# FFN1's seven products chained in two PSUM banks, with ScalarE copies between them, and its four output blocks handled one at a time

## The chip, the cores and the metric

The kernel is a hand-scheduled Bass program on one core of a Trainium2 chip. Five instruction streams (TensorE, ScalarE, VectorE, GpSimd, SyncE) run side by side and meet only at semaphores. The metric is the device time of one launch in microseconds, lower is better; the times are medians of several executions.

## The reference, cut to what matters

```
# q, k, v: (2, 6016, 256); w_in: (256, 2048); w_out: (2048, 256), all fp32
qn = q / (norm(q, axis=1) + 1e-6);  kn = k / (norm(k, axis=1) + 1e-6)
s = kn.transpose(0, 2, 1) @ qn / tau           # 256 x 256 per batch
a = softmax(s)
x = (v @ a).reshape(12032, 256)
h = x @ w_in                                   # FFN1
g = h * sigmoid(h)                             # silu
out = g @ w_out                                # FFN2
```

## The kernel before, in words

**Attention.** The first 96 us read q and k, sum the 256 x 256 scores on TensorE and form the softmax. The probabilities are multiplied into w_in (eight `fold` groups per batch, `fold(b, n)`, six matmuls each), so that x never exists: FFN1 is v times a folded weight matrix. Every fp32 operand of a fast matmul is split in two fp32r parts, a high one by a ScalarE copy (it rounds) and a low one by a VectorE subtraction; one product is then three matmuls, high by high, high by low, low by high.

**FFN.** The tokens are handled in 12 steps (`ALL`; six per batch), five of 2 x 512 tokens and one of 2 x 448 (`NARROW`) per batch, so steps 5 and 11 are the narrow ones. In each step a loop runs over 8 pairs of blocks of d_ff, so there are 96 pairs. For one pair, FFN1 is a 2 x 2 block product by a Strassen-Winograd scheme: seven products P1 to P7 instead of eight, of seven factors made from the weights (A11, A12, A22, S1 to S4) and seven made from the tokens. With U1 = P1 + P6, the four blocks of h are

```
c11 = P1 + P2      c12 = U1 + P5 + P3      c22 = U1 + P5 + P7      c21 = U1 + P7 + P4
```

Each block gets silu, is split in a high and a low part, and enters FFN2, which sums over all pairs of a step in the four banks of `ps_o` (two column halves by two token halves). FFN2 of a pair is done while FFN1 of the next pair runs. A pair is thus 7 products and 8 output parts, 15 groups of three matmuls, 45 matmuls.

**Who adds.** Before, P1, P6, P5, P7 have a bank of `ps_h` each (`BANK_P1` and so on). TensorE adds P2 onto P1, P3 onto P5 and P4 onto P7; VectorE does the rest in five additions per pair (L956, L960, L963, L978, L980). ScalarE copies P1 out (L728). The blocks go in couples: c22 and c11 lie in `h_a`, c12 and c21 in `h_b`; c22 and c11 get silu singly (L747, L750) and one rounding of 1024 columns (L754), c12 and c21 one silu (L760) and one rounding (L705) of 1024 columns, and each couple one subtraction of 1024 columns on VectorE (L982, L949).

**Order of the work.** Each engine does its instructions in the order of the code; there is no planner. TensorE does P1, P6, P5, P7, then the four output parts of couple a, then P2, P3, P4, then the four parts of couple b. Steps 1 to 4 and 7 to 10 run in hardware loops of two steps; the other four are written out.

**Side jobs.** During a step the tokens of the next step are summed, rounded and split (`sum_t123`, `round_t12`, `round_v`, `round_t34` and their VectorE halves, one of them in each of the pairs 2 to 6). In step 0 `round_a(0, pair + 1)` and `split_a` make the weight factors of the next pair. In steps 5 and 6, at the eight pairs numbered by `reload_at`, `round_a(1, old)` makes the factors of the second batch; it is two ScalarE copies of 384 and 512 columns, which stand after the last silu of the pair. After pair 0 of each step `copy_out` takes the results of the step before out of `ps_o`.

**Opening.** Pair 0 of step 0 has no outputs of an earlier pair; in their place TensorE does the eight folds of the second batch, whose first needs `probs_split`, a VectorE subtraction (L883), for the second time.

Of the kernel before, what the change touches and what calls it, by code (L numbers as in the profile page):

```python
# [37 lines left out]
BANK_P1, BANK_P6, BANK_P5, BANK_P7 = range(4)  # L38


def channel_attention_ffn(nc, q, k, v_t, tau, w_in, w_out, out_t):
# [36 lines left out]
    with ExitStack() as ctx:  # L78
# [60 lines left out]
        h_a = sb("h_a", [P, 2, TOK])  # L139
        h_b = sb("h_b", [P, 2, TOK])  # L140
        g_hi_a = sb("g_hi_a", [P, 2, TOK], F32R)
        g_lo_a = sb("g_lo_a", [P, 2, TOK], F32R)
        g_hi_b = sb("g_hi_b", [P, 2, TOK], F32R)
        g_lo_b = sb("g_lo_b", [P, 2, TOK], F32R)
# [132 lines left out]
        def _(sp):  # L277
# [43 lines left out]
            for step in range(ALL - 1):  # L321

                n = tokens_of(step)[1]
                for late, t in enumerate((1, 0)):
                    sp.wait_ge(out_copied, 2 * step + late + 3)
# [5 lines left out]
            for late, t in enumerate((1, 0)):  # L331
                last = out_half(ALL - 1, t)
                sp.wait_ge(last_copied_dve, late + 1)
                sp.dma_start(last[:, 0, :], out_sb[:, t, 0, 0:NARROW]).then_inc(out_stored, 16)
                if late == 0:
                    sp.wait_ge(last_copied_act, 1)
                    sp.dma_start(last[:, 1, :], out_sb[:, t, 1, 0:NARROW]).then_inc(out_stored, 16)

            sp.wait_ge(out_stored, 32 * ALL + 64)
# [87 lines left out]
        def _(pe):  # L427
# [63 lines left out]
            def product(pair, par, n, bank, a, t, start, stop):  # L491
                w_hi, w_lo = a_hi(pair)[:, a, :], a_lo(pair)[:, a, :]
                x_hi, x_lo = b_hi[par][:, t, 0:n], b_lo[par][:, t, 0:n]
                nc.tensor.matmul(ps_h[:, bank, 0:n], w_hi, x_hi, start=start, stop=False, skip_group_check=True)  # L494
                nc.tensor.matmul(ps_h[:, bank, 0:n], w_hi, x_lo, start=False, stop=False, skip_group_check=True)  # L495
                return nc.tensor.matmul(ps_h[:, bank, 0:n], w_lo, x_hi, start=False, stop=stop,  # L496
                                        skip_group_check=True)

            def first_products(n, pair, par, tok, folded=False):

                pe.wait_ge(silu_11, n + 1)
                if folded:
                    pe.wait_ge(wp_copied, FOLDS - 3)
# [557 lines left out]
```

## Time and profile before

| | |
|---|---|
| median of 3 runs | 1074.42 us (1074.38 to 1074.58) |
| profiled execution, first to last instruction | 1072.1 us |
| TensorE matmul busy | 1067.7 us, 4848 matmuls |
| weight loads busy | 902.5 us |
| VectorE busy | 730.0 us, 68% |
| ScalarE busy | 633.9 us, 59% |
| granted TensorE clock | 1.000 |

The profiled execution is known by its span only; the median of the runs is 2.3 us above it, which is what lies around the first and the last instruction. Busy time counts the instructions themselves. TensorE's matmuls overlap: each shows as some 0.39 us although a new one starts every 0.23 us, so its rate is read from start to start. ScalarE and VectorE also start an instruction up to 0.1 us before the one ahead of it has ended.

### The profile page before, as it was taken

The numbers are of one execution on the slowest core, as the hardware profiler recorded it, in microseconds if no ns is written. First come the engines' busy times: TensorE is split into PE (matmuls) and PEld (weight loads), VectorE is DVE, ScalarE is ACT, GpSimd is POOL, SyncE is SP. The second block draws the span as 40 slices with busy tenths as digits, with TensorE's granted clock in tenths as the row PEclk, the third lists the DMA queues.
The fourth block names the chain that finished last, engine by engine and source line by source line (L and its number), as shares of the span: only waits on it lengthen the run. The fifth ranks groups of instructions, "written<-read, shape, count | busy, mean of one in ns | idle before, by whom it ended". The sixth has DMA issues, their size and how long they took to land.

```text
span 1072.1 us, 13055 instructions
## 1 busy us (share of the span) xinstructions
PE 1067.7 (100%) x4848; PEld 902.5 (84%) x4848; DVE 730.0 (68%) x941; ACT 633.9 (59%) x789; POOL 62.0 (6%) x33
## 2 busy tenths in 40 slices
PE   9999999999999999999999999999999999999998
PEld 8988888888888888888999888888888888888998
DVE  6889787567566566566788776667567566566665
ACT  7998665555555555555666655555555555555554
POOL 3792000000000000000000000000000000000000
PEclk9999999999999999999999999999999999999999
DMA  9991000200200200200200200200200200200100
GB/s 358 397 362 40 1 1 1 79 1 1 79 1 0 78 0 0 73 0 0 79 1 1 74 1 1 79 1 1 79 1 1 78 0 0 73 0 0 40 1 35
DMA packets 26365, 54.08 MB, mean 50 GB/s; under 512 B 2512, under 2 KB 6864, under 8 KB 26320
## 3 DMA queue, kind: packets, MB, share of 16 engines
q1 hardware_dynamic: 25888, 52.86, 13.5%
q8 instruction: 27, 0.44, 0.2%
q10 hardware_dynamic: 432, 0.62, 0.2%
q14 instruction: 18, 0.15, 0.0%
HBM read 41.16 MB, written 12.32 MB: 50 GB/s over the span
## 4 chain that ended last, share of the span: by engine, by line
PE 99%; DMA 0%; SPq 0%; ACT 0%; issue 0%
PE ps_o L530 16%; PE ps_o L531 16%; PE ps_o L529 16%; PE ps_h L496 14%; PE ps_h L495 14%; PE ps_h L494 14%; PE ps_o L434 5%; PE ps_o L449 1%; PE ps_o L456 1%; DMA qk<-k_dram 0%; PE ps_h L486 0%; PE ps_h L488 0%; PE ps_h L487 0%; PE ps_o L487 0%; PE ps_o L486 0%; PE ps_o L488 0%
## 5 line engine op out<-in xcount | busy, mean ns | idle before, releaser
L496 PE MATMUL ps_h<-b_hi,a_lo_rest 128*128 128x512 f32 (+1 forms) x504 | 194.1, 385 | 0.0
L495 PE MATMUL ps_h<-b_lo,a_hi_rest 128*128 128x512 f32 (+1 forms) x504 | 194.1, 385 | 0.0
L494 PE MATMUL ps_h<-b_hi,a_hi_rest 128*128 128x512 f32 (+1 forms) x504 | 194.0, 385 | 0.0
L978 DVE TENSOR_TENSOR h_b<-ps_h,u 128x512 f32<-128x512 f32 x96 | 66.4, 692 | 162.2 <-PE ps_h L496 162.1
L956 DVE TENSOR_TENSOR u<-ps_h,u 128x512 f32<-128x512 f32 x96 | 66.4, 692 | 142.4 <-PE ps_h L496 91.2
L750 ACT ACTIVATE h_a<-ps_h 128x512 f32<-128x512 f32 x96 | 57.4, 598 | 162.6 <-PE ps_h L496 162.6
L530 PE MATMUL ps_o<-g_lo_a,wo_hi 128*128 128x512 f32 (+1 forms) x384 | 147.9, 385 | 0.0
L529 PE MATMUL ps_o<-g_hi_b,wo_hi 128*128 128x512 f32 (+1 forms) x384 | 147.9, 385 | 0.0
L531 PE MATMUL ps_o<-g_hi_b,wo_lo 128*128 128x512 f32 (+1 forms) x384 | 147.9, 385 | 0.0
L529 PE MATMUL ps_o<-g_hi_a,wo_hi 128*128 128x512 f32 (+1 forms) x384 | 147.9, 385 | 0.0
L530 PE MATMUL ps_o<-g_lo_b,wo_hi 128*128 128x512 f32 (+1 forms) x384 | 147.8, 385 | 0.0
L531 PE MATMUL ps_o<-g_hi_a,wo_lo 128*128 128x512 f32 (+1 forms) x384 | 147.8, 385 | 0.0
L760 ACT ACTIVATE h_b<-h_b 128x1024 f32<-128x1024 f32 x96 | 102.0, 1063 | 42.5 <-DVE h_b L980 42.5
L728 ACT ACTIVATE u<-ps_h 128x512 f32<-128x512 f32 x96 | 57.3, 597 | 115.9 <-PE ps_h L496 115.8
L982 DVE TENSOR_TENSOR g_lo_a<-h_a,g_hi_a 128x1024 fp32r<-128x1024 f32 x96 | 116.8, 1217 | 1.6 <-ACT g_hi_a L754 1.6
L949 DVE TENSOR_TENSOR g_lo_b<-h_b,g_hi_b 128x1024 fp32r<-128x1024 f32 x95 | 115.4, 1215 | 0.0
L747 ACT ACTIVATE h_a<-h_a 128x512 f32<-128x512 f32 x96 | 60.8, 633 | 90.7 <-DVE h_a L963 90.6
L494 PEld LDWEIGHTS ps_h<-b_hi,a_hi_rest 128*128 128x128 f32 x504 | 94.6, 188 | 17.6
L495 PEld LDWEIGHTS ps_h<-b_lo,a_hi_rest 128*128 128x128 f32 x504 | 94.6, 188 | 17.6
L496 PEld LDWEIGHTS ps_h<-b_hi,a_lo_rest 128*128 128x128 f32 x504 | 94.6, 188 | 17.5
L754 ACT ACTIVATE g_hi_a<-h_a 128x1024 fp32r<-128x1024 f32 x96 | 101.9, 1062 | 4.6
L705 ACT ACTIVATE g_hi_b<-h_b 128x1024 fp32r<-128x1024 f32 x95 | 100.1, 1054 | 0.0
(138 smaller groups left out, 1602.1 us busy)
## 6 DMA issues: line engine op xcount, KB each, us to landing
v_raw<-v_t_dram SPq DMA_DIRECT2D x40, 256.0 KB, 3.7
out_t_dram<-v_raw SPq DMA_DIRECT2D x20, 512.0 KB, 3.2
qk<-q_dram SPq DMA_DIRECT2D x17, 384.0 KB, 10.8
qk<-k_dram SPq DMA_DIRECT2D x17, 384.0 KB, 11.8
wp_raw<-q_dram SPq DMA_DIRECT2D x7, 384.0 KB, 10.4
wp_raw<-k_dram SPq DMA_DIRECT2D x7, 384.0 KB, 11.8
w_in_raw<-w_in_dram SPq DMA_DIRECT2D x4, 512.0 KB, 11.8
wo_raw<-w_out_dram SPq DMA_DIRECT2D x4, 512.0 KB, 12.3
```

The source lines that it names most:

```text
L494: nc.tensor.matmul(ps_h[:, bank, 0:n], w_hi, x_hi, start=start, stop=False, skip_group_check=True)
L495: nc.tensor.matmul(ps_h[:, bank, 0:n], w_hi, x_lo, start=False, stop=False, skip_group_check=True)
L496: return nc.tensor.matmul(ps_h[:, bank, 0:n], w_lo, x_hi, start=False, stop=stop, skip_group_check=True)
L529: nc.tensor.matmul(out, wo_hi[:, block_, d], g_hi[:, i, 0:tok], start=start, stop=False)
L530: nc.tensor.matmul(out, wo_hi[:, block_, d], g_lo[:, i, 0:tok], start=False, stop=False)
L531: return nc.tensor.matmul(out, wo_lo[:, block_, d], g_hi[:, i, 0:tok], start=False, stop=stop)
L705: nc.scalar.activation(g_hi_b[:], h_b[:], ACT.Copy).then_inc(hi_b, 1)
L754: nc.scalar.activation(g_hi_a[:], h_a[:], ACT.Copy).then_inc(hi_a, 1)
L760: nc.scalar.activation(h_b[:], h_b[:], ACT.Silu).then_inc(silu_b, 1)
L949: nc.vector.tensor_tensor(g_lo_b[:], h_b[:], g_hi_b[:].bitcast(F32), ALU.subtract).then_inc(lo_b, 1)
L956: nc.vector.tensor_tensor(u[:], ps_h[:, BANK_P6, :], u[:], ALU.add).then_inc(u_made, 1)
L982: nc.vector.tensor_tensor(g_lo_a[:], h_a[:], g_hi_a[:].bitcast(F32), ALU.subtract).then_inc(lo_a, 1)
```

## The change

**What it does.** FFN1 now uses two banks, `BANK_X` and `BANK_Y`. P1 goes into X. ScalarE copies it to Y, from PSUM to PSUM (`seed_u1`). P6 is added in X, which then holds U1, and P2 in Y, which then holds c11. ScalarE copies U1 to `u` (`copy_u`); P5 is added in X; ScalarE copies that to `w` (`copy_w`); P3 is added in X, which then holds c12. P7 starts afresh in Y; VectorE adds `w` for c22 (`make_c22`); P4 is added in Y and VectorE adds `u` for c21 (`make_c21`). Two VectorE additions per pair are left of five, and ScalarE has three copies where it had one. The four blocks are no longer coupled: four silus, four roundings and four subtractions of 512 columns per pair, each with its own semaphores.

**Order on TensorE.** Called groups 0 to 14 of a pair in the text: P1, outputs of H12 and H22 (first column half), P6, P2, output H12 (second half), P5, output H22, P7, output H11, P3, output H21, P4, output H11, output H21. The outputs are those of the pair before. P1 waits for `silu_12`, P6 and P2 for `u1_seeded`, P5 for `u_copied`, P7 for `silu_11`, P3 for `w_copied`, P4 for `c22_made`, each output for the `lo` of its block.

In the diff below, the second `pair_step` is ScalarE's.

**Other edits.** The loops over steps are written out on all engines. The narrow steps now use 448 columns on ScalarE and VectorE as well (but P7 of the last narrow pair of the first batch has 512). The copies out of `ps_o` are four of 512 columns instead of two of 1024, in pairs 0 and 1, all by ScalarE but the last. The last output is stored by three DMAs where four were used. `round_t34`'s VectorE half and that of `round_t12` move by one pair.

```diff
-BANK_P1, BANK_P6, BANK_P5, BANK_P7 = range(4)
+BANK_X, BANK_Y = range(2)
+H11, H12, H21, H22 = range(4)
...
+            def p1(n, pair, par, tok):
+                if n:
+                    pe.wait_ge(silu_12, n)
+                else:
+                    pe.wait_ge(wp_copied, FOLDS // 2 + BANK_X + 1)
+                product(pair, par, tok, BANK_X, A11, B11, True).then_inc(p1_done, 1)
+
+            def p6(n, pair, par, tok):
+                pe.wait_ge(u1_seeded, n + 1)
+                product(pair, par, tok, BANK_X, S2, T2, False).then_inc(p6_done, 1)
...
+            def p5(n, pair, par, tok):
+                pe.wait_ge(u_copied, n + 1)
+                product(pair, par, tok, BANK_X, S1, T1, False).then_inc(p5_done, 1)
...
+                p1(n, pair, par, tok)
+                output(n - 1, 0, 0, H12)
+                output(n - 1, 1, 0, H22)
+                p6(n, pair, par, tok)
+                p2(n, pair, par, tok)
+                output(n - 1, 0, 1, H12)
+                p5(n, pair, par, tok)
+                output(n - 1, 1, 1, H22)
+                p7(n, pair, par, tok)
+                output(n - 1, 0, 0, H11)
+                p3(n, pair, par, tok)
+                output(n - 1, 1, 0, H21)
+                p4(n, pair, par, tok)
+                output(n - 1, 0, 1, H11)
+                output(n - 1, 1, 1, H21)
...
+            def opening_pair():
+                pe.wait_ge(v_split, 3)
+                pe.wait_ge(a_split, 1)
+                p1(0, 0, 0, TOK)
+                pe.wait_ge(probs_split, 2)
+                fold(1, 0)
+                fold(1, 1)
+                p6(0, 0, 0, TOK)
+                p2(0, 0, 0, TOK)
+                fold(1, 2)
+                p5(0, 0, 0, TOK)
+                fold(1, 3)
+                p7(0, 0, 0, TOK)
+                fold(1, 4)
+                p3(0, 0, 0, TOK)
+                fold(1, 5)
+                p4(0, 0, 0, TOK)
+                fold(1, 6)
+                fold(1, 7)
...
+            def closing_outputs(n):
+                output(n, 0, 0, H12)
+                output(n, 1, 0, H22)
+                output(n, 0, 1, H12)
+                output(n, 1, 1, H22)
...
             def pair_step(n):                       (ScalarE)
+                if n > 1:
+                    silu_c21(n - 1, before)
+                round_h(n - 1, before, H21, silu_21)
+                seed_u1(n, tok)
+                if it and pair == 0:
+                    copy_out(it - 1, 1, 0)
+                if it and pair == 1:
+                    copy_out(it - 1, 0, 1)
+                if it == 0 and pair < PAIRS - 1:
+                    round_a(0, pair + 1)
+                if it < ALL - 1 and pair == 3:
+                    round_t12(it + 1, 1 - par)
+                if it < ALL - 1 and pair == 4:
+                    round_v(it + 1, 1 - par)
+                if it < ALL - 1 and pair == 6:
+                    round_t34(it + 1, 1 - par)
+                copy_u(n, tok)
+                silu_c11(n, tok)
+                copy_w(n, tok)
+                if it and pair == 0:
+                    copy_out(it - 1, 1, 1)
+                silu_c22(n, tok)
+                silu_c12(n, tok)
+                round_h(n, tok, H22, silu_22)
+                round_h(n, tok, H12, silu_12)
+                if it and pair == 0:
+                    copy_out(it - 1, 0, 0)
+                round_h(n, tok, H11, silu_11)
+                place = n - PAIRS * (STEPS - 1)
+                if place in reload_at:
+                    old = reload_at[place]
+                    act.wait_ge(p4_done, PAIRS * (STEPS - 1) + old + 1)
+                    round_a(1, old)
```

**TensorE, the opening pair.** The rows before show the last product ahead of the folds, and the first fold (L486, into `ps_o`), which comes after P1, P6, P5 and P7.

```order
L494 MATMUL ps_h<-b_hi,a_hi_first 128x512 [waits wp_copied,c12_made]
L495 MATMUL ps_h<-b_lo,a_hi_first 128x512
L496 MATMUL ps_h<-b_hi,a_lo_first 128x512
L494 MATMUL ps_h<-b_hi,a_hi_first 128x512 [waits wp_copied,c21_made]
L495 MATMUL ps_h<-b_lo,a_hi_first 128x512
L496 MATMUL ps_h<-b_hi,a_lo_first 128x512
L486 MATMUL ps_o<-w_in_hi,probs_hi 128x512 [waits probs_split]
```

Now, from P1 (L484 to L486 are the product's three matmuls in the changed file, L475 to L477 a fold's):

```order
L484 MATMUL ps_h<-b_hi,a_hi_first 128x512 [waits wp_copied,a_split,v_split]
L485 MATMUL ps_h<-b_lo,a_hi_first 128x512
L486 MATMUL ps_h<-b_hi,a_lo_first 128x512
L475 MATMUL ps_o<-w_in_hi,probs_hi 128x512 [waits probs_split]
L476 MATMUL ps_o<-w_in_lo,probs_hi 128x512
L477 MATMUL ps_o<-w_in_hi,probs_lo 128x512
```

The fold that waits for `probs_split` has moved forward past three products and stands right behind P1.

**ScalarE, a pair of steps 5 and 6 in which the weight factors are remade.** Before, from the rounding of couple b of the pair before to the two roundings of weights (L668, L670):

```order
L705 ACTIVATE g_hi_b<-h_b 128x1024 [waits o2_done,silu_b]
L747 ACTIVATE h_a<-h_a 128x512 [waits c22_made]
L750 ACTIVATE h_a<-ps_h 128x512 [waits lo_a,p2_done]
L754 ACTIVATE g_hi_a<-h_a 128x1024 [waits o1_done,silu_11,silu_22]
L760 ACTIVATE h_b<-h_b 128x1024 [waits c21_made,c12_made]
L668 ACTIVATE a_hi_rest<-wp_raw 128x384 [waits wp_copied,p4_done]
L670 ACTIVATE a_hi_rest<-sums 128x512 [waits a_summed]
L728 ACTIVATE u<-ps_h 128x512 [waits c21_made,p1_done]
```

Now, from the silu of c22 to the seed of the next pair (L747 rounds the blocks 22, 12, 11 and later 21; L672 and L674 round the weights, L741 is the silu of c21, L713 the seed):

```order
L737 ACTIVATE h<-h 128x512 [waits c22_made]
L733 ACTIVATE h<-ps_h 128x512 [waits lo_12,p3_done]
L747 ACTIVATE g_hi<-h 128x512 [waits used_22,silu_22]
L747 ACTIVATE g_hi<-h 128x512 [waits used_12,silu_12]
L747 ACTIVATE g_hi<-h 128x512 [waits used_11,silu_11]
L672 ACTIVATE a_hi_rest<-wp_raw 128x384 [waits wp_copied,p4_done]
L674 ACTIVATE a_hi_rest<-sums 128x512 [waits a_summed]
L741 ACTIVATE h<-h 128x512 [waits c21_made]
L747 ACTIVATE g_hi<-h 128x512 [waits used_21,silu_21]
L713 ACTIVATE ps_h<-ps_h 128x512 [waits c21_made,p1_done]
```

The roundings of weights stood right ahead of the copy of P1 (L728). Now a silu and a rounding stand between them and the seed that takes its place.

**VectorE, one pair.** Before:

```order
L956 TENSOR_TENSOR u<-ps_h,u 128x512 [waits p6_done,u1_copied]
L960 TENSOR_TENSOR h_a<-ps_h,u 128x512 [waits lo_a,p5_done,u_made]
L963 TENSOR_TENSOR h_a<-ps_h,h_a 128x512 [waits p7_done,u5_made]
L949 TENSOR_TENSOR g_lo_b<-h_b,g_hi_b 128x1024 [waits hi_b]
L978 TENSOR_TENSOR h_b<-ps_h,u 128x512 [waits lo_b,p3_done]
L980 TENSOR_TENSOR h_b<-ps_h,u 128x512 [waits p4_done]
L982 TENSOR_TENSOR g_lo_a<-h_a,g_hi_a 128x1024 [waits hi_a]
```

Now (L1004 are the four subtractions, L992 makes c22, L999 makes c21):

```order
L1004 TENSOR_TENSOR g_lo<-h,g_hi 128x512 [waits hi_11]
L1004 TENSOR_TENSOR g_lo<-h,g_hi 128x512 [waits hi_21]
L992 TENSOR_TENSOR h<-ps_h,w 128x512 [waits lo_22,w_copied,p7_done]
L1004 TENSOR_TENSOR g_lo<-h,g_hi 128x512 [waits hi_22]
L999 TENSOR_TENSOR h<-ps_h,u 128x512 [waits lo_21,p4_done]
L1004 TENSOR_TENSOR g_lo<-h,g_hi 128x512 [waits hi_12]
```

Three additions are gone, and the subtraction for block 12 stands behind that for block 22 and behind the addition that makes c21.

## Rows read from the trace of the kernel before

**Rows 1.** The page's first part: busy time, share, instructions.

```profile
PE 1067.7 (100%) x4848; PEld 902.5 (84%) x4848; DVE 730.0 (68%) x941; ACT 633.9 (59%) x789; POOL 62.0 (6%) x33
```

**Rows 2.** Waits of TensorE, whole span, the longest: us in total, times, longest.

```profile
PE ps_o L585 <- POOL ones L343: 1.1, 1, 1.1
```

**Rows 3.** Windows, FFN: PE, PEld, DVE, ACT, POOL busy; clock, DMA share, GB/s.

```profile
97.00:1069.00 972.00, 971.99 (x4364) 818.92 (x4363) 654.01 (x843) 549.58 (x676) 0.00 (x0) 1.00 0.07 23
```

**Rows 4.** Timeline of one wide pair: start, us, engine, line, [idle before].

```profile
305.81 0.39 PE L496 MATMUL ps_h<-b_hi,a_lo_rest 128*128 128x512 f32 x1
...
306.23 0.60 ACT L728 ACTIVATE u<-ps_h 128x512 f32<-128x512 f32 x1 [1.55 <-PE ps_h L496]
...
306.49 0.39 PE L496 MATMUL ps_h<-b_hi,a_lo_rest 128*128 128x512 f32 x1
...
306.73 1.05 ACT L705 ACTIVATE g_hi_b<-h_b 128x1024 fp32r<-128x1024 f32 x1
...
306.98 0.69 DVE L956 TENSOR_TENSOR u<-ps_h,u 128x512 f32<-128x512 f32 x1 [1.19 <-PE ps_h L496]
...
308.44 0.69 DVE L963 TENSOR_TENSOR h_a<-ps_h,h_a 128x512 f32<-128x512 f32 x1
...
309.04 1.22 DVE L949 TENSOR_TENSOR g_lo_b<-h_b,g_hi_b 128x1024 fp32r<-128x1024 f32 x1
...
309.16 0.63 ACT L747 ACTIVATE h_a<-h_a 128x512 f32<-128x512 f32 x1
```

**Rows 5.** Timeline, TensorE held by a GpSimd instruction (scoring).

```profile
38.31 3.48 POOL L354 TENSOR_TENSOR qk_parts<-wp_raw,qk_parts 128x1536 fp32r<-128x1536 f32 x1 [3.24 <-ACT qk_parts L676]
...
41.85 0.19 PEld L452 LDWEIGHTS ps_o<-qk_parts 128*128 128x128 f32 x1 [0.26 <-POOL qk_parts L354]
...
42.07 0.28 PE L454 MATMUL ps_o<-qk_parts 128*128 128x256 f32 x1
...
42.19 0.28 PE L456 MATMUL ps_o<-qk_parts 128*128 128x256 f32 x1
```

**Rows 6.** Groups by form: count | busy us, mean ns of one | idle before.

```profile
L747 ACT ACTIVATE h_a<-h_a 128x512 f32<-128x512 f32 x96 | 60.8, 633 | 90.7 <-DVE h_a L963 90.6
...
L695 ACT ACTIVATE b_hi<-v_raw 128x1536 fp32r<-128x1536 f32 x12 | 17.8, 1479 | 0.0
...
L670 ACT ACTIVATE a_hi_rest<-sums 128x512 fp32r<-128x512 f32 x12 | 7.4, 619 | 0.0
L668 ACT ACTIVATE a_hi_rest<-wp_raw 128x384 fp32r<-128x384 f32 x12 | 6.1, 511 | 0.0
L662 ACT ACTIVATE wp_raw<-ps_o,row_sum 128x512 f32<-128x512 f32 x8 | 5.3, 688 | 2.2 <-PE ps_o L488 2.2
...
L747 ACT ACT_TABLE_LOAD x1 | 1.3, 1283 | 0.0
...
L635 ACT ACTIVATE ps_o<-ps_o 128x256 f32<-128x256 f32 x2 | 0.7, 368 | 2.0 <-PE ps_o L465 2.0
...
L909 DVE TENSOR_TENSOR a_lo_rest<-sums,a_hi_rest 128x512 fp32r<-128x512 f32 x12 | 8.2, 686 | 0.0
```

**Rows 7.** Timeline of the opening: TensorE's second product, VectorE, and ScalarE's runs.

```profile
89.14 2.40 ACT L662 ACTIVATE wp_raw<-ps_h,row_sum 128x512 f32<-128x512 f32 x4
...
96.59 0.39 PE L494 MATMUL ps_h<-b_hi,a_hi_first 128*128 128x512 f32 x1
...
96.78 0.69 DVE L883 TENSOR_TENSOR probs_lo<-ps_o,probs_hi 128x512 fp32r<-128x512 f32 x1 [0.49 <-ACT probs_hi L653]
...
98.63 2.96 ACT L682 ACTIVATE wo_hi<-wo_raw 128x1024 fp32r<-128x1024 f32 x3
```

**Rows 8.** Timeline of the end: narrow matmuls and the last copy.

```profile
1067.20 0.37 PE L530 MATMUL ps_o<-g_lo_b,wo_hi 128*128 128x448 f32 x1
...
1068.63 0.37 PE L531 MATMUL ps_o<-g_hi_b,wo_lo 128*128 128x448 f32 x1
...
1069.03 0.54 ACT L823 ACTIVATE v_raw<-ps_o 128x448 f32<-128x448 f32 x1 [0.61 <-PE ps_o L531]
```

More of the change, by code:

```diff
@@ L323, in _ @@
                 n = tokens_of(step)[1]
-                for late, t in enumerate((1, 0)):
-                    sp.wait_ge(out_copied, 2 * step + late + 3)
+                for t in (1, 0):
+                    for c in range(CK):
+                        sp.wait_ge(out_copied[CK * t + c], step + 1)
                     sp.dma_start(out_half(step, t), out_sb[:, t, :, 0:n]).then_inc(out_stored, 16)
@@ L330, in _ @@
                     load_v(step + 2)
[L331 to L339, printed above, removed]
+            last = out_half(ALL - 1, 1)
+            for c in range(CK):
+                sp.wait_ge(out_copied[CK + c], ALL)
+            sp.dma_start(last, out_sb[:, 1, :, 0:NARROW]).then_inc(out_stored, 16)
+            sp.wait_ge(out_copied[0], ALL)
+            sp.dma_start(out_half(ALL - 1, 0)[:, 0, :], out_sb[:, 0, 0, 0:NARROW]).then_inc(out_stored, 16)
+            sp.wait_ge(out_stored, 32 * ALL + 48)
         @block.gpsimd
@@ L489, in fold, with product @@
                 mm.then_inc(wp_summed, 1)
-            def product(pair, par, n, bank, a, t, start, stop):
+            def product(pair, par, tok, bank, a, t, start):
                 w_hi, w_lo = a_hi(pair)[:, a, :], a_lo(pair)[:, a, :]
[L493 to L497, printed above, removed]
@@ new lines, in p4, with output @@
+            def p4(n, pair, par, tok):
+                pe.wait_ge(c22_made, n + 1)
+                product(pair, par, tok, BANK_Y, A22, T4, False).then_inc(p4_done, 1)
+            def output(n, f, c, g, stop=False):
+                it, pair = divmod(n, PAIRS)
+                tok = tokens_of(it)[1]
+                t = g % 2
+                if f == 0 and pair == 0:
+                    if it:
+                        pe.wait_ge(out_copied[CK * t + c], it)
+                    else:
+                        pe.wait_ge(wp_copied, 2 * FOLDS)
+                        pe.wait_ge(wo_split, PARTS)
+                pe.wait_ge(lo[g], n + 1)
+                block_, d = 2 * pair + f, slice(c * P, (c + 1) * P)
+                out = ps_o[:, CK * t + c, 0:tok]
+                last = pair == PAIRS - 1 and f == 1
+                nc.tensor.matmul(out, wo_hi[:, block_, d], g_hi[:, g, 0:tok], start=(pair == 0 and f == 0), stop=False,
+                                 skip_group_check=True)
+                nc.tensor.matmul(out, wo_hi[:, block_, d], g_lo[:, g, 0:tok], start=False, stop=False,
+                                 skip_group_check=True)
+                mm = nc.tensor.matmul(out, wo_lo[:, block_, d], g_hi[:, g, 0:tok], start=False, stop=last,
+                                      skip_group_check=True)
+                if c == 1:
+                    mm.then_inc(used[g], 1)
+                if c == 0 and last:
+                    mm.then_inc(out_summed[t], 1)
```

450 lines of the change are left out of this document (189 added, 261 removed).

## The prediction

> **What bounds the kernel now.** I read the page's totals first: TensorE is busy for 1067.7 of 1072.1 us, VectorE for 68% and ScalarE for 59% [rows 1]. A busy share of matmuls says little, so the list of TensorE's waits comes next: the longest is 1.1 us, at the very start, for a constant, and none lies in the FFN [rows 2]. The windows then show the FFN as one block, 972 us at a granted clock of 1.00, that is at 2.4 GHz, without a break [rows 3]. The timeline of a pair gives the rate: from the end of one product to the end of the next, three matmuls, 0.68 us [rows 4]. A pair of 15 groups takes 10.2 us. So TensorE is the bound, it never waits, and only the number of matmuls or their spacing could make the FFN shorter.
>
> **What the change can save.** It issues the same 45 matmuls per pair. Taken away are three VectorE additions per pair, 0.69 us each [rows 4]; added are two ScalarE copies of 0.60 us and, by the uncoupling, some fixed time. TensorE waits for neither now, so this gives nothing back. The loops that are written out give nothing either, as TensorE has no wait at their ends [rows 2]. All that is left is what new waits cost. TensorE's slack against ScalarE must be worked out group by group.
>
> **The prices.** After the last matmul of a group starts, ScalarE starts 0.42 us later (305.81 to 306.23); VectorE's L956, whose wait for P6 is the second of two, starts 0.49 us after, so a second wait costs 0.07 when it is the late one; from VectorE's end to ScalarE's start it is 0.03 (309.13 to 309.16) [rows 4], and from ScalarE's to VectorE's I take the same. The last matmul starts 0.45 us into its group, so a group's signal is at its start + 0.87. ScalarE starts its next instruction 0.10 us before the old one ends (306.23 + 0.60 to 306.73), VectorE 0.09 us before (308.44 + 0.69 to 309.04) [rows 4]. A producer that ends late costs TensorE more than its lateness: GpSimd ended at 41.79, the weight load started at 41.85, and the next matmul at 42.07 instead of the 0.12 us later that 256 columns take (42.07 to 42.19), so a result must be there 0.06 + 0.10 = 0.16 us ahead of its group [rows 5]. Durations of 512 columns: silu in SBUF 0.63, rounding 0.62, a split 0.69 [rows 6]. A copy from PSUM to PSUM of 512 columns is not in the trace. Bounds: 0.37, what 256 columns take, and 0.62, the dearest copy of 512. With 0.84 ns a column (from 512 to 1536 columns, 619 to 1479 ns) 256 more give 0.58, which I take [rows 6]. "ScalarE: Activation LUTs" of the Trainium skill (Step-by-step: what each stage is for) says that ScalarE writes PSUM faster than SBUF; its direction agrees with 0.58 against 0.60. By the upper bound each remade pair below would cost 0.04 more and each wide pair 0.02, 1.9 us in all; by the lower one a remade pair costs 0.21 less.
>
> **1. The opening fold.** The fold that waits for `probs_split` now follows P1. It would start at 96.59, where the second product starts before; L883 ends at 96.78 + 0.69 = 97.47 [rows 7], + 0.16 = 97.63. **1.04 us.** Before, three products covered this.
>
> **2. The first outputs.** They wait for the last copy of folded weights. ScalarE has no gap from `copy_u` on, which starts at 101.22 (the folds start at 97.63, two take 2.72, then P6's 0.87). Starts add up: the copy 0.60 whole, as the table load of 1.28 [rows 6] doesn't overlap it, 1.30 to the silu's start, silu 0.49, folded copies 0.57 each (four in 2.40, the last 0.69) and roundings of w_out 0.95 each (three in 2.96, the last 1.06) [rows 6, 7]; down to the rounding of 22 that is 0.60 + 1.30 + 0.49 + 0.57 + 0.95 + 0.49 + 0.57 + 0.95 + 0.57 + 0.53 + 0.49 + 0.57 = 8.08, so 109.30, ended 109.92. VectorE splits it (109.95, next start + 0.60), does w_out's last part (1.13) and ends c21 at 112.37; silu 112.40, two folded copies, the last starting at 113.50 and lasting 0.69: 114.19, + 0.16 = 114.35. TensorE is there at 97.63 + 8 x 1.36 + 7 x 0.68 = 113.27. **1.08 us.**
>
> **3. A wide pair in steady state.** Two chains close in on TensorE. (a) Group 13 releases the rounding of 11: 13 x 0.68 + 0.87 + 0.07 = 9.78. Then silu of c21 10.30, rounding 10.96, seed 11.48, done 12.06, + 0.16 = 12.22; P6 is due at 18 x 0.68 = 12.24. (b) From P3's start: signal 0.87, silu 0.49, rounding of 22 0.62, 0.03, split of 22 0.60, c21 0.61, split of 12 0.69, 0.16 = 4.07; output H12 is due after 6 groups, 4.08. Both fit by 0.01 to 0.02 us. I take **0**, but this is a knife's edge: each 0.01 us too little costs 0.8 us over some 80 wide pairs.
>
> **4. The narrow pairs.** A narrow matmul takes 0.204 (67.20 to 68.63, seven starts), a group 0.61; the signal is at 0.41 + 0.40 = 0.81 [rows 8]. Chain (b), with 64 columns less in each: 0.81 + 0.44 + 0.57 + 0.03 + 0.54 + 0.55 + 0.62 + 0.16 = 3.72 against 3.66: 0.06 in 10 pairs, **0.60 us**; at the very end there is no P1 between, so 3.72 - 3.05, **0.67 us**.
>
> **5. Weights remade in steps 5 and 6.** The two roundings (0.41 + 0.52) now stand ahead of the silu of c21, in chain (a): 12.22 + 0.93 - 12.24 = 0.91 in four pairs that precede a wide one. Four that precede a narrow one: 8.81 (13 groups, 0.81, 0.07), + 0.47 + 0.93 + 0.60 + 0.47 + 0.53 + 0.16 = 11.97 against 10.98, 0.99. **7.60 us.** Before, they lay in ScalarE's idle time ahead of the copy of P1, 1.55 us in a plain pair [rows 4].
>
> **6. Step 0.** Here `round_a` (0.93) stands between seed (starting 1.28 into the pair) and `copy_u`. In pairs 3 and 6 a rounding of 1024 columns (0.95) comes on top: 1.28 + 0.48 + 0.93 + 0.95 + 0.60 + 0.16 = 4.40, P5 due at 4.08: 0.32 each. In pair 4 it has 1536 columns (1.48 less the overlap of 0.10) [rows 6]: 0.75. **1.39 us.** In later steps `copy_u` fits (pair 4: 1.28 + 0.48 + 1.38 + 0.76 = 3.90).
>
> **7. The rest.** P7 at full width once: 0.08 us. The copies out and the loads of tokens behind them end a pair before VectorE needs them. The tail after the last matmul is as before (signal, copy, one DMA) [rows 8].
>
> Sum: 1.04 + 1.08 + 0 + 0.60 + 0.67 + 7.60 + 1.39 + 0.08 = 12.5 us. The span of the profiled execution would go from 1072.1 to 1084.6; the runs' median is 2.3 us above the span, so 1074.4 + 12.5 = 1086.9, say 1087 us.
>
> **The rivals.**
> - *The steady chains don't fit.* If chain (a) or (b) is 0.05 to 0.15 us longer than I add up (a wait that costs 0.03 more in two or three places is enough), TensorE waits in nearly every pair: 95 x 0.05 to 0.15 on top is 5 to 14 us, 1091 to 1101. For it speaks that nine small steps are summed to a hundredth; against it, that each has a row. Chance 0.17.
> - *The remade pairs cost less.* If ScalarE gets to the rounding of 11 without the wait for group 13, chain (a) starts 0.6 us sooner and a remade pair costs 0.3: 7.6 shrinks to about 2.8, 1082; with cheaper openings 1079. Against: the wait is in the code and group 13 is the last but one. Chance 0.10.
> - *The clock falls.* Now TensorE is at 2.4 GHz and never waits in the FFN [rows 2, 3]; with a wait in each of many pairs it could be granted 1.2 GHz for stretches, where a matmul of 512 columns takes 0.2 us more: 9 us for each pair at that level, so one fall per remade pair is 1160. "TensorE: Matmul & The Clock Gate" of the Trainium skill (A second HAM failure mode: psum-queue depth-cycling) reports such swings from short idles between groups that cycle through banks. No run here shows it, and in my sum TensorE idles for at most 1.1 us at a time. Chance 0.03.
> - *Not slower.* Matmuls start 0.227 us apart, 512 columns at 2.4 GHz are 0.213. If this 0.013 depends on the change of banks and chaining shortens it, 4320 matmuls pay back; from 0.0029 each (12.5 / 4320) the loss is gone, and all of it would be 58 us, 1029. Against: products and outputs change banks in different ways and start equally far apart, 0.68 per group. Chance 0.04, half of it no change.
>
> **How the numbers follow.** The forecast's own case has 0.66, with 1084 to 1091: below, the seed at its lower bound (1.7 less over eight pairs) and openings a us cheaper; above, chain sums off by 0.04 in each wide pair, 3 us, and a us in the openings. The range 1082 to 1095 adds most of the cheaper case and half of the first rival, and leaves some 0.2 out. Changes under 0.2%, 2.1 us, are what this kernel's measurement hardly tells from none. Slower 0.96, same 0.02, faster 0.02.
>
> **What would show it.** TensorE's waits should have a line for P6 (behind the seed, 8 times near 0.9), one for the first matmul of an output part behind VectorE's split (1.1 us once in the opening, 0.7 once at the end, some 0.06 in narrow pairs, about nothing in wide ones), three for P5 in step 0, and 1.0 for the first fold in `ps_o`. Wide pairs outside steps 0, 5 and 6 should take 10.2 us. A pair of 10.25 or more means the first rival; a remade pair of 10.5 means the second; a window's clock under 1.00 the third; a pair under 10.1 the fourth.

## The result, and the profile after

The changed kernel takes 1094.94 us (1094.01 to 1095.43), the kernel before 1074.4 (1074.1 to 1074.58): slower by a ratio of 1.0192 (1.0177 to 1.0206), 20.5 us where 12.5 were forecast. The direction and most of the terms were right; in the profiled execution one term that was set to nothing is 5.3 us, and 1.8 us come from a part that the change doesn't touch.

The page of the changed kernel, span and first part; then a window over the FFN, with the columns of [rows 3]:

```profile
span 1092.8 us, 13207 instructions
PE 1079.2 (99%) x4848; PEld 890.1 (81%) x4848; DVE 551.7 (50%) x843; ACT 764.1 (70%) x1291; POOL 62.2 (6%) x33
98.00:1090.00 992.00, 983.43 (x4366) 807.35 (x4365) 473.87 (x746) 680.98 (x1181) 0.00 (x0) 1.00 0.07 23
```

The same 4848 matmuls, VectorE 178 us less and ScalarE 130 more than in [rows 1], the clock at 1.00 as in [rows 3]. What is new is that TensorE waits. The list of waits has these of its weight loads in the FFN (us in total, times, longest; `...` stands for lines that are left out):

```profile
PEld ps_o L536 <- DVE g_lo L1004: 13.5, 82, 0.8
PEld ps_h L484 <- ACT ps_h L713: 9.1, 10, 1.1
PEld ps_o L536 <- issue: 2.2, 9, 0.4
PEld ps_h L484 <- ACT u L717: 1.8, 3, 0.9
PEld ps_o L475 <- DVE probs_lo L928: 1.6, 1, 1.6
PEld ps_o L536 <- ACT wp_raw L666: 1.3, 1, 1.3
```

Four lines are the waits that the prediction named: ten on the seed (eight of them large), three on `copy_u`, one fold, one first output. The first line is not: 82 waits of an output part for VectorE's split, so in nearly every pair, where "about nothing" was expected. The nine under "issue" are the same output part in pair 1 of steps 1 to 4 and 6 to 10, where it also waits for a copy out; but for step 6 the split ends as late there as elsewhere (0.16 us ahead), so that 91 output parts wait in all. A wait of a weight load isn't yet lost time, so starts of matmuls have to be compared. The trace has all 4848 in both kernels; a pair's length is counted from P1 to the next P1:

| | forecast, us | measured in the profiled execution, us |
|---|---|---|
| ahead of P1 of the opening (scoring, softmax) | 0 | 1.44 (from 95.89 to 97.34) |
| opening pair, with the fold's wait | 1.04 | 1.42 |
| pair 1, first outputs | 1.08 | 1.15 |
| step 0, pairs 3, 4, 6 | 1.39 | 1.63 |
| 71 plain wide pairs | 0 | 5.33 (10.25 to 10.31 in most, before 10.20; 0.29 each in pair 1 of step 6 and pair 0 of step 10) |
| eight remade pairs | 7.60 | 7.93 (0.94 to 1.06 each) |
| 11 plain narrow pairs | 0.68 with P7 | 1.05 |
| the end | 0.67 | 0.73 |
| last matmul, before 1068.63, now 1089.31 | 12.5 | 20.7 |

### The profile page after: what moved, and what is told of

Read it like the earlier page. It is cut to its first block, busy times and chain, and to the rows that moved or that the text cites. A ratio compares the mean times of both kernels' runs of the same rounds, so it can differ in the third digit from the quotient of the medians.

```text
span 1092.8 us, 13207 instructions
## 1 busy us (share of the span) xinstructions
PE 1079.2 (99%) x4848; PEld 890.1 (81%) x4848; DVE 551.7 (50%) x843; ACT 764.1 (70%) x1291; POOL 62.2 (6%) x33
## 4 chain that ended last, share of the span: by engine, by line
PE 88%; ACT 6%; issue 3%; DVE 2%; DMA 1%; SPq 0%; ACTq 0%
PE ps_o L536 15%; PE ps_o L540 15%; PE ps_o L538 15%; PE ps_h L484 14%; PE ps_h L486 14%; PE ps_h L485 14%; ACT ps_h L634 3%; DVE square_sum L891 1%; DMA wp_raw<-k_dram 1%; ACT ps_h L713 0%; ACT h L741 0%; ACT qk_parts L680 0%; PE ps_o L475 0%; PE ps_o L476 0%; PE ps_o L477 0%
## 5 line engine op out<-in xcount | busy, mean ns | idle before, releaser
L1004 DVE TENSOR_TENSOR g_lo<-h,g_hi 128x512 fp32r<-128x512 f32 (+1 forms) x384 | 252.1, 677 | 208.3 <-ACT g_hi L747 208.2
L536 PE MATMUL ps_o<-g_hi,wo_hi 128*128 128x512 f32 (+1 forms) x768 | 297.9, 388 | 1.3 <-ACT wp_raw L666 0.9
L540 PE MATMUL ps_o<-g_hi,wo_lo 128*128 128x512 f32 (+1 forms) x768 | 296.9, 387 | 0.0
L538 PE MATMUL ps_o<-g_lo,wo_hi 128*128 128x512 f32 (+1 forms) x768 | 296.6, 386 | 0.0
L747 ACT ACTIVATE g_hi<-h 128x512 fp32r<-128x512 f32 (+1 forms) x384 | 227.9, 620 | 41.5 <-PE ps_o L540 38.3
L992 DVE TENSOR_TENSOR h<-ps_h,w 128x512 f32<-128x512 f32 (+1 forms) x96 | 65.3, 680 | 299.6 <-PE ps_h L486 299.6
L484 PE MATMUL ps_h<-b_hi,a_hi_rest 128*128 128x512 f32 (+1 forms) x504 | 195.9, 389 | 4.5 <-ACT ps_h L713 3.9
L486 PE MATMUL ps_h<-b_hi,a_lo_rest 128*128 128x512 f32 (+1 forms) x504 | 194.7, 386 | 0.0
L536 PEld LDWEIGHTS ps_o<-g_hi,wo_hi 128*128 128x128 f32 x768 | 144.1, 188 | 41.4 <-DVE g_lo L1004 13.5
L540 PEld LDWEIGHTS ps_o<-g_hi,wo_lo 128*128 128x128 f32 x768 | 144.2, 188 | 27.5
L538 PEld LDWEIGHTS ps_o<-g_lo,wo_hi 128*128 128x128 f32 x768 | 144.3, 188 | 24.2
L484 PEld LDWEIGHTS ps_h<-b_hi,a_hi_rest 128*128 128x128 f32 x504 | 94.6, 188 | 32.7 <-ACT ps_h L713 6.5
L486 PEld LDWEIGHTS ps_h<-b_hi,a_lo_rest 128*128 128x128 f32 x504 | 94.6, 188 | 18.3
L484 PE MATMUL ps_h<-b_hi,a_hi_first 128*128 128x512 f32 (+1 forms) x168 | 65.2, 388 | 1.4 <-ACT ps_h L713 1.4
L486 PE MATMUL ps_h<-b_hi,a_lo_first 128*128 128x512 f32 (+1 forms) x168 | 64.8, 386 | 0.0
```

The lines of the kernel that those rows point to most:

```text
L484: nc.tensor.matmul(out, w_hi, x_hi, start=start, stop=False, skip_group_check=True)
L486: return nc.tensor.matmul(out, w_lo, x_hi, start=False, stop=True, skip_group_check=True)
L536: nc.tensor.matmul(out, wo_hi[:, block_, d], g_hi[:, g, 0:tok], start=(pair == 0 and f == 0), stop=False, skip_group_check=True)
L538: nc.tensor.matmul(out, wo_hi[:, block_, d], g_lo[:, g, 0:tok], start=False, stop=False, skip_group_check=True)
L540: mm = nc.tensor.matmul(out, wo_lo[:, block_, d], g_hi[:, g, 0:tok], start=False, stop=last, skip_group_check=True)
L747: nc.scalar.activation(g_hi[:, g, 0:tok], h[:, g, 0:tok], ACT.Copy).then_inc(hi[g], 1)
```

## What the two surprises look like

**A plain wide pair.** Timeline of the changed kernel around P1 and P6 (rows of P1's end, the first output part, P6, and what releases them):

```profile
301.33 0.63 ACT L747 ACTIVATE g_hi<-h 128x512 fp32r<-128x512 f32 x1 [0.46 <-PE ps_o L540]
...
301.59 1.28 DVE L1004 TENSOR_TENSOR g_lo<-h,g_hi 128x512 fp32r<-128x512 f32 x2
...
302.20 0.39 PE L486 MATMUL ps_h<-b_hi,a_lo_rest 128*128 128x512 f32 x1
302.32 0.19 PEld L536 LDWEIGHTS ps_o<-g_hi,wo_hi 128*128 128x128 f32 x1 [0.15 <-DVE g_lo L1004]
302.43 0.39 PE L536 MATMUL ps_o<-g_hi,wo_hi 128*128 128x512 f32 x1
...
302.66 0.40 PE L538 MATMUL ps_o<-g_lo,wo_hi 128*128 128x512 f32 x1
...
303.05 0.58 ACT L713 ACTIVATE ps_h<-ps_h 128x512 f32<-128x512 f32 x1
...
303.68 0.19 PEld L484 LDWEIGHTS ps_h<-b_hi,a_hi_rest 128*128 128x128 f32 x1
303.81 0.40 PE L484 MATMUL ps_h<-b_hi,a_hi_rest 128*128 128x512 f32 x1
```

The split of block 12 (the first of the two at 301.59) ends at 302.27. Its output part starts at 302.43, 0.23 after L486: on time, and the split was ready 0.16 us ahead of it, as the prediction's chain (b) had it. The seed takes 0.58, as taken. Both chains were summed rightly, and still the pair lasts 10.25. The loss lies behind: the weight load started at 302.32, while an undisturbed one starts with the matmul before it, here at 302.20. P6's load is late too, by 0.10 (303.68; the matmul ahead started at 303.58), too little for the list of waits. From the output part's first matmul on, the next thirteen start 230, 233, 230, 227, 227, 230, 241, 224, 231, 235, 229, 232, 231 ns apart, then again 227 and 226. That is some 0.05 us per pair that no single gap shows: the thirteen spacings are 0.231 us on average.

**The scoring part.** VectorE and GpSimd, changed kernel, then the same kernel in a later execution (`changed_again` below):

```profile
81.37 2.53 DVE L896 TENSOR_TENSOR square_sum<-square_sum 128x512 f32<-128x512 f32 x1
83.82 2.40 POOL L355 TENSOR_TENSOR w_in_lo<-w_in_raw,w_in_hi 128x1024 fp32r<-128x1024 f32 x1 [0.46 <-ACT w_in_hi L690]
83.94 2.82 DVE L897 TENSOR_TENSOR square_sum<-square_sum 128x512 f32<-128x512 f32 x1
```

```profile
83.23 0.69 DVE L897 TENSOR_TENSOR square_sum<-square_sum 128x512 f32<-128x512 f32 x1
83.31 2.88 POOL L355 TENSOR_TENSOR w_in_lo<-w_in_raw,w_in_hi 128x1024 fp32r<-128x1024 f32 x1 [0.67 <-ACT w_in_hi L690]
83.84 2.38 DVE L923 TENSOR_SCALAR row_sum<-row_sum 128x2 f32<-128x2 f32 x1
```

Where GpSimd's subtraction starts first (83.82 against 83.94), VectorE's addition takes 2.82 us and ends when the subtraction is over, at about 86.2, plus its own 0.6; where VectorE is first, it takes 0.69. The Trainium skill ("SBUF — State Buffer", SBUF: two separate sides) states that VectorE with two SBUF inputs and GpSimd take an exclusive lock on a shared port pair, for a whole instruction, whoever starts first. The rows of the addition agree. VectorE's next instruction, L923, has two columns and one input and is held as well: it ends at 86.22, as the subtraction does (86.19), and in `front_apart` and `all_apart` below, where nothing holds it, it takes 0.16 us. So VectorE waits for a GpSimd instruction in either case, and in the changed kernel's execution for one more. Here 0.1 us decides over 2.1 us on VectorE, 1.44 us at P1, and 0.35 more in the fold's wait, since the subtraction that the fold waits for (L928) starts 1.23 us after P1's start instead of 0.89.

## The experiments

"Over before" is the difference of the medians on the same chip. What the kernels share with the changed one isn't repeated.

**Give chain (b) room.** In `h22_first` the first two output parts change places (the first and last flags of their bank with them).

```diff
...
-                output(n - 1, 0, 0, H12)
                 output(n - 1, 1, 0, H22)
+                output(n - 1, 0, 0, H12)
...
```

> The first two output parts of a pair change places: H22, then H12, so that the split of block 12 may come 0.68 us later without TensorE waiting (chain b); chain a, the seed ahead of P6, stays at its edge. If both chains are late by a hair in nearly every pair of the changed kernel (20.6 us over before, some 5 of them as 0.05 to 0.07 us in each of some 76 plain wide pairs), the list of waits loses the 82 waits of an output part for VectorE's split, and a plain wide pair falls from 10.25 or 10.27 to between 10.20 and 10.24, so 1 to 4 us less, plus 0.6 us at the very end and some 0.5 in the narrow pairs: 15 to 18.5 us over before. Rival: the wider spacing of the matmuls between the first output part and the second H12 part has nothing to do with a late weight load but with ScalarE and VectorE reading banks while TensorE adds in them: then a plain pair stays at 10.25 to 10.27 and only the end gains, 19.5 to 20 us over before.

Measured: ratio 1.0168 (1.0155 to 1.0182), 18.0 us over before. The 82 waits are gone, and instead P6's load waits in 93 pairs; a plain wide pair of steps 1 to 4 and 7 to 9 is 10.25 every time.

```profile
PEld ps_h L484 <- ACT ps_h L714: 22.7, 93, 1.1
```

Timeline of one P6 (the seed, its weight load, the matmul ahead and P6's first two):

```profile
302.54 0.58 ACT L714 ACTIVATE ps_h<-ps_h 128x512 f32<-128x512 f32 x1
...
303.04 0.39 PE L541 MATMUL ps_o<-g_hi,wo_lo 128*128 128x512 f32 x1
...
303.17 0.19 PEld L484 LDWEIGHTS ps_h<-b_hi,a_hi_rest 128*128 128x128 f32 x1 [0.16 <-ACT ps_h L714]
303.27 0.39 PE L484 MATMUL ps_h<-b_hi,a_hi_rest 128*128 128x512 f32 x1
...
303.50 0.39 PE L485 MATMUL ps_h<-b_lo,a_hi_rest 128*128 128x512 f32 x1
```

Chain (a) alone costs 0.05 us, again without delaying its own matmul (303.04 to 303.27), and again over the matmuls behind it. One late load or two make nearly the same loss, so the pair itself gained only 0.00 to 0.06 (it was 10.25 to 10.31), less than was expected. The end lost 0.6 of its 0.7 us.

**Give chain (a) room.** In `h11_early` the rounding of 11 is released 0.55 us sooner (ScalarE's last copy out goes behind it).

```diff
                 p3(n, pair, par, tok)
-                output(n - 1, 1, 0, H21)
+                output(n - 1, 0, 1, H11)
                 p4(n, pair, par, tok)
-                output(n - 1, 0, 1, H11)
+                output(n - 1, 1, 0, H21)
                 output(n - 1, 1, 1, H21)
```

> The second H11 output part moves from group 13 to group 11 (ahead of P4), the first H21 part from 11 to 13, and ScalarE's last copy out goes behind the rounding of 11. The rounding of 11 then starts some 0.55 us sooner, so chain a (rounding 11, silu and rounding of 21, seed, P6) gets that much slack; chain b stays at its edge. Remade pairs: the wait of P6 falls from some 0.95 to 0.4 us in eight pairs, 4.4 us less. Plain wide pairs: if lateness of either chain widens the spacing, between 10.20 and 10.25, 0 to 4 us less. So 12 to 16.5 us over before against 20.6 of the changed kernel. Rival (the spacing is not due to lateness): only the 4.4 us, 16 to 16.5 over before with plain pairs at 10.25 to 10.27. If the rounding of 11 doesn't really hang on group 13, the remade pairs keep their 0.95 and nothing changes.

Measured: 1.0138 (1.0122 to 1.0153), 15.0 over before. The wide remade pairs fall from 11.16 or 11.17 to between 10.59 and 10.61, by about the 0.55 that the chain gained: the rounding of 11 did hang on group 13. Plain pairs go to 10.21 to 10.29. (In this profiled execution a load held the scoring part as well: P1 of the opening at 98.44.)

**Both.**

> Both edits together: chain b has 0.68 us of slack and chain a 0.55. If late weight loads are what costs the plain pairs, all plain wide pairs are 10.20 and all plain narrow ones 9.12, the end has no wait, and what is left is the opening (fold 1.1 to 1.4, first outputs 1.15), step 0 (1.5), the remade pairs at 0.4 each (3.2), and what the scoring part happened to lose in the profiled execution (1.4): 7.5 to 9.5 us over before. Rival (spacing not due to lateness): 5 us more, 12.5 to 14.5 over before.

Measured: 1.0097 (1.0081 to 1.0112), 10.0 over before (7.5 to 9.5 were expected), 9.5 by the last matmul of the profiled execution. All plain wide pairs of steps 1 to 4 and 7 to 10 last 10.20, as before, and the narrow ones of step 11 9.12 or 9.13. In step 5, among remade pairs, two plain ones still take 9.21 and 9.30, which was not expected and not followed. The list of waits, which had 82 of an output part:

```profile
PEld ps_h L484 <- ACT ps_h L714: 5.0, 9, 1.0
PEld ps_o L475 <- DVE probs_lo L929: 1.6, 1, 1.6
```

So the wider spacing hangs on the late loads, and not on who reads the banks meanwhile; that rival has fallen.

**How late is late.** `dose` is `both_chains` with two idle subtractions ahead of the split of 12, the second wider from pair to pair (256 columns, and 32 to 480), in steps 1 to 4 and 7 to 10.

```diff
                 make_c21(n, tok)
+                dose(n)
                 split_h(n, tok, H12)
```

> On top of both_chains (every plain wide pair 10.20) VectorE gets two more subtractions ahead of the split of block 12, one of 256 columns and one whose width grows by 14 columns a pair, 32 to 480, so that the split reaches the first H12 output part from some 0.5 us before its price of 0.16 us to 0.2 us after it. If a late weight load costs on its own even where its own matmul is on time, the pair's excess over 10.20 is about nil while the split ends more than some 0.25 to 0.3 us ahead of its due matmul, jumps to some 0.05 us when it ends 0.15 to 0.25 ahead, and then grows one for one. Rival (the 0.16 us that the prediction took is the whole price): nil down to 0.16 us ahead, then one for one, with no step.

Measured, 62 plain wide pairs by how long before its output part was due (0.227 us after the matmul ahead) the split ended; mean of the pair's excess over 10.20:

| split ends ahead by, us | pairs | excess, us (least to most) |
|---|---|---|
| over 0.29 | 16 | 0.00 |
| 0.24 to 0.29 | 7 | 0.03 (0.00 to 0.05) |
| 0.19 to 0.24 | 7 | 0.03 (0.00 to 0.06) |
| 0.15 to 0.19 | 5 | 0.03 (0.00 to 0.05) |
| 0.12 to 0.15 | 4 | 0.06 |
| 0.09 to 0.12 | 5 | 0.08 |
| 0.06 to 0.09 | 4 | 0.12 |
| 0.03 to 0.06 | 4 | 0.16 |
| 0.00 to 0.03 | 4 | 0.19 |
| up to 0.05 late | 6 | 0.22 |

A pair with a large dose (split of 12 the first of the three at 475.53, ending at 476.22):

```profile
475.53 1.89 DVE L1006 TENSOR_TENSOR g_lo<-h,g_hi 128x512 fp32r<-128x512 f32 x3
...
476.00 0.39 PE L542 MATMUL ps_o<-g_hi,wo_lo 128*128 128x512 f32 x1
...
476.27 0.19 PEld L538 LDWEIGHTS ps_o<-g_hi,wo_hi 128*128 128x128 f32 x1 [0.30 <-DVE g_lo L1006]
476.27 0.50 PE L538 MATMUL ps_o<-g_hi,wo_hi 128*128 128x512 f32 x1
...
476.60 0.40 PE L540 MATMUL ps_o<-g_lo,wo_hi 128*128 128x512 f32 x1
...
476.84 0.39 PE L542 MATMUL ps_o<-g_hi,wo_lo 128*128 128x512 f32 x1
```

The free limit is 0.28 to 0.29 us: the load's ordinary start, 0.227 ahead of its matmul, plus the 0.054 that a load starts after VectorE's end. Between there and 0.15 a pair loses 0 to 0.06, uneven from pair to pair; from there the loss grows about one for one. In the rows above the matmul is 0.04 late, the next is 0.34 behind it instead of 0.23 (the load that was not made ahead), and 0.02 follows after: 0.17 in all, where the prediction's price would have said 0.15. The step was there as expected, only less clean than expected. The Trainium skill ("TensorE: Matmul & The Clock Gate", the table at the head) says that TensorE's queue pulls weight loads ahead of matmuls in flight; that a wait at a load stops this is in line with the rows, but why the thirteen or so matmuls behind start 0.231 us apart on average (0.224 to 0.241) no row shows.

**The remade weights.** `remade_earlier` changes only the place of two roundings (and the places of pairs 0 and 1, one pair later).

```diff
-        reload_at = {max(2 * pair - 1, 0): pair for pair in range(PAIRS)}
+        reload_at = {max(2 * pair - 1, pair + 1): pair for pair in range(PAIRS)}
...
                 copy_w(n, tok)
+                place = n - PAIRS * (STEPS - 1)
+                if place in reload_at:
+                    old = reload_at[place]
+                    act.wait_ge(p4_done, PAIRS * (STEPS - 1) + old + 1)
+                    round_a(1, old)
...
                 round_h(n, tok, H11, silu_11)
-                place = n - PAIRS * (STEPS - 1)
...
```

> Only the two roundings of remade weights (0.93 us) move, from behind the rounding of 11 to the place ahead of the silu of c22, where ScalarE waits 1.49 us for VectorE in a plain wide pair. The eight remade pairs should fall to the plain ones' 10.25 (and 9.2): 7.2 to 7.8 us less than the changed kernel, 12.8 to 13.5 over before. Rival: the roundings delay the silu of c22 and through it the split of 12 (chain b has no slack), then each 0.1 us that they overrun costs 0.1 us, and half of the gain or less is seen, 16 to 18 over before.

Measured: 1.0133 (1.0117 to 1.0148), 13.5 over before. Steps 5 and 6 together take 156.5 us instead of 163.5 (before 154.6); the seed's waits are down to these:

```profile
PEld ps_h L484 <- ACT ps_h L713: 0.7, 3, 0.4
```

Seven us from the place of 0.93 us of ScalarE work in eight pairs: term 5 stands.

**The opening.** In `opening_products_first` P6 and P2 go ahead of the first two folds, and the wait for the probabilities with these.

```diff
                 p1(0, 0, 0, TOK)
+                p6(0, 0, 0, TOK)
+                p2(0, 0, 0, TOK)
                 pe.wait_ge(probs_split, 2)
                 fold(1, 0)
                 fold(1, 1)
-                p6(0, 0, 0, TOK)
-                p2(0, 0, 0, TOK)
```

> The changed kernel with P6 and P2 of the opening ahead of its first two folds. P6 now waits for the seed, which in the changed kernel's trace starts at 99.93 us, behind ScalarE's rounding of the probabilities, a folded copy and two roundings of weights, so the wait behind P1 grows from 1.4 to some 2.6 us. If the waits of the opening stand by themselves, as the prediction added them, the first matmul of pair 2 of step 0 comes 1.2 us later. Rival: the first output part of pair 1 is held by ScalarE's chain of folded copies anyway, so what is lost behind P1 is got back there; the 1.15 us of pair 1 fall to nearly nothing and pair 2 starts at the same time, within 0.3 us.

One execution, 1096.86 us. From its P1 to that of pair 1 it took 18.34 us instead of 17.08, and pair 1 still 11.33 (11.35 in the changed kernel): the 1.26 was not got back. The longest wait is the one that was forecast (the seed, 2.4):

```profile
PE ps_h L484 <- ACT ps_h L713: 7.7, 9, 2.4
```

The terms of the opening add up, because ScalarE's run without a gap, on which the first output of pair 1 hangs, starts behind a group of TensorE and moves along with it. Here it starts with the copy behind the first fold:

```profile
104.92 0.69 ACT L666 ACTIVATE wp_raw<-ps_o,row_sum 128x512 f32<-128x512 f32 x1 [2.19 <-PE ps_o L477]
105.50 0.59 ACT L717 ACTIVATE u<-ps_h 128x512 f32<-128x512 f32 x1
```

`copy_u` starts 6.95 us after P1 (98.55), in the changed kernel 5.72 (103.06 after 97.34).

**Loops written out, in the kernel before.**

> The kernel before with its loops over steps written out and nothing else changed. By the prediction written-out loops give and cost nothing in the FFN: within 0.3 us of before. Rival: the longer program shifts the start of the scoring part so that VectorE's second addition of rows meets a GpSimd instruction, as in the changed kernel's trace (2.82 us where it took 0.69): then the first product starts 1.0 to 1.4 us later and the kernel is 1 to 1.8 us over before.

Measured: 1.0001 (0.9992 to 1.001), -0.1 us. From P1 of the opening to the last matmul it is 972.73 us in both. Neutral, and no collision in the scoring part either.

**The scoring part.** `front_apart` adds a wait on GpSimd.

```diff
+            pool.wait_ge(rows_added[1], 1)
             split_w_in(3)
```

> The changed kernel with one more wait on GpSimd: its last but one subtraction (w_in, fourth part) starts only once VectorE has added the rows of squares. If it is the overlap of the two that stretches VectorE's addition from 0.69 to 2.82 us, the addition takes 0.69 again, P1 of the opening starts near 95.9 us instead of 97.3, and the wait of the first fold falls from 1.53 to 1.2: 1.4 to 1.8 us less than the changed kernel, 18.8 to 19.3 over before. Rival: the stretch comes from something else (code that is loaded), then it stays and the time with it, 20.6 over before.

> The changed kernel once more, as it is. If the collision of VectorE's second addition of rows with GpSimd in the scoring part is settled by the order of instructions, it is there again (2.8 us for 0.69, P1 near 97.3); if it is a matter of a few tenths of a us in the loads, it may be gone (P1 near 96). The plain wide pairs should be at 10.25 to 10.31 as before, and the time 20 to 21 us over before.

`front_apart`: VectorE's addition takes 0.69 again and the fold's gap (from the matmul ahead of it) is 1.17 instead of 1.53.

```profile
85.00 0.69 DVE L898 TENSOR_TENSOR square_sum<-square_sum 128x512 f32<-128x512 f32 x1
85.61 0.16 DVE L924 TENSOR_SCALAR row_sum<-row_sum 128x2 f32<-128x2 f32 x1
...
85.77 2.40 POOL L355 TENSOR_TENSOR w_in_lo<-w_in_raw,w_in_hi 128x1024 fp32r<-128x1024 f32 x1 [1.35 <-DVE square_sum L898]
```

But in the profiled execution VectorE came to its additions 1.06 us later (82.43 against 81.37), so P1 starts at 97.01 (an estimate without that: 95.95), and the plain pairs lasted 10.27 in most. The ratio is 1.0189 (1.0175 to 1.0203), 20.0 us over before: the gain isn't seen in the time. `changed_again`, the changed kernel itself, has no collision, P1 at 95.73, opening pair 1.07 over before, plain wide pairs 10.23 to 10.37 in nearly all, last matmul at 1087.04; 1.0186 (1.0171 to 1.0202), 19.8 over before. So the collision is not set by the program, and the two profiled executions of one kernel differ by 2.3 us, of which 1.61 lie ahead of P1 and 0.35 in the opening pair. It was there in seven of nine profiled executions of kernels of the changed kind without the added wait, and in neither of the two of the kind before; whether that is chance, these few don't tell.

**Everything together.** `all_places` is `both_chains` with the roundings of `remade_earlier`, and in step 0 the roundings of tokens behind `copy_w`; `all_apart` adds the wait of `front_apart`.

> both_chains with the two roundings of remade weights moved ahead of the silu of c22, and in step 0 the roundings of tokens moved behind the copy of w. What is left is the opening: the wait of the first fold 1.07 to 1.4, first outputs 1.15, and 0 to 1.4 in the scoring part. So 2.2 to 4 us over before. If the moved roundings collide with chain b (its slack is 0.68 now), a few tenths more.

> all_places with the GpSimd wait of front_apart. Left of the 4.8 us that all_places was over before are the wait of the first fold (1.1), the first outputs (1.2, or up to 0.4 more where the fold's wait was shorter) and a few tenths in steps 1 to 11: 2.7 to 3.5 us over before. If the collision was not what cost the 1.7 us, it stays at 4.8.

`all_places`: 1.0051 (1.0037 to 1.0065), 4.8 over before, more than expected by 0.8; with the collision 1.33, opening pair 1.41, pair 1 1.15, and 0.9 in small waits from step 1 on, which I had put at nothing. `all_apart`: 1.0037 (1.0023 to 1.0050), 3.9 over before (2.7 to 3.5 were expected), 3.0 by the last matmul. It shows what the collision costs better than `front_apart`: VectorE comes to its additions at 81.15, in `all_places` at 81.27, and P1 starts at 95.75 and 97.22. TensorE's remaining waits in its FFN:

```profile
PEld ps_o L538 <- ACT wp_raw L668: 1.3, 1, 1.3
PEld ps_o L476 <- DVE probs_lo L936: 1.2, 1, 1.2
...
PEld ps_h L485 <- ACT ps_h L715: 0.5, 2, 0.3
```

Some sixteen of the 20 us are gone by order alone and one wait on GpSimd, with the same matmuls and copies. No version here beats the kernel before: that one has no wait in the FFN, and chaining takes away no matmul and leaves their spacing as it was (10.20 per pair).

## Why the prediction was right or wrong

**1. The opening fold, 1.04.** 1.42 in the first execution, of which 0.35 is the collision; 1.07 in `changed_again`. Right.

**2. The first outputs, 1.08.** 1.15, and it comes on top of the fold's wait, as `opening_products_first` shows. Right, and by the chain that was summed: in the changed kernel ScalarE last idles for c21 (L741, 0.88 us) and then does two folded copies.

**3. "Both fit by 0.01 to 0.02 us. I take 0."** This is the step that failed: the term is 5.3 us, 0.075 on average over 71 pairs. The sums of the chains were right, to about 0.01 us; what was wrong is the price read off [rows 5], "a result must be there 0.06 + 0.10 = 0.16 us ahead of its group". That is when a result no longer delays its own matmul. To cost nothing it must be there 0.28 to 0.29 us ahead, so that the weight load starts at its ordinary time; in between lies a loss of up to 0.06 us that appears only in the matmuls behind. The first rival had the size (10.25 and more, 1091 to 1101) with another reason, longer chains or several dearer waits in them. That the time, 1094.94, still lies just inside the range of 1082 to 1095 is owed to the half of this rival that the range took in, and not to the sum. [Rows 5] could not show it: one wait in the scoring part, of 256 columns, read no further than the next matmuls.

**4. Narrow pairs 0.60 and end 0.67.** Measured 1.05 (with P7's 0.08) and 0.73: the same price, too small by some 0.03 a pair. **5. Remade pairs 7.60.** 7.93; moving them gave back 7.0 of 163.5 in two steps, giving chain (a) 0.55 us gave back as much per wide pair. Right, so the second rival is out. **6. Step 0, 1.39.** 1.63, three pairs, each 0.06 to 0.10 high, the price again. **7.** Written-out loops: nothing, right.

The granted clock is 1.000 over the changed kernel (0.999 in `opening_products_first`, the lowest of all, as in some executions of the kernel before), and matmuls without a wait start 0.227 us apart in both kernels, so the third and the fourth rival are out.

What the prediction didn't have: 1.44 us ahead of the opening, from code that the change leaves alone. Without it and its 0.35 in the fold's wait the last matmul would be 18.9 us later, not 20.7. The executions that were only timed don't tell which of them had the collision; the medians are 20.5 and 19.8 us over before.

Two more places: P6 of pair 0 of step 10 starts 0.14 us later in its pair than in that of step 2, at 2.22 us instead of 2.08 (the pair lost 0.29), in the changed kernel and in `changed_again`, and the first output part of pair 1 of step 6 0.19 later (it lost 0.29 as well). Their causes were not followed.

## What to carry to other kernels

Where TensorE runs without a gap, ask of each result that it waits for not whether it arrives before its matmul, but whether it arrives before the weight load's ordinary start, one whole matmul earlier and a bit: 0.28 us here. If it does not, the pair loses some hundredths with no gap between matmuls to be seen, and over 71 pairs that was 5 us. When a chain of copies must be taken in, first move what stands in it and can stand elsewhere: the two roundings cost 7 us in one place and next to nothing in another.

## What the runs showed of the hardware

- A semaphore that stops a weight load costs TensorE even when the matmul behind it is on time: matmuls of 512 columns then start 0.231 us apart on average (0.224 to 0.241), for about thirteen of them, instead of 0.227.
- When the load starts only as its matmul does, the next matmul comes 0.34 us after it instead of 0.23.
- A ScalarE copy of 512 columns from PSUM to PSUM takes 0.58 us (`seed_u1`), one from PSUM to SBUF 0.60 (`copy_u`).
- VectorE's addition of 128x512 in SBUF took 2.8 us instead of 0.69 when a GpSimd subtraction of 1024 columns had started 0.1 us ahead of it, in seven of nine profiled executions.
